# Complex linear attention: the per-chunk state update as one multiply-and-add per head, and the mask step in two parts

## The chip, the cores and the metric

One core of a Trainium2 chip. The metric is the device time of one launch in microseconds; the kernel before takes 1109.41 us (median of 3 runs, 1108.03 to 1109.7). TensorE is PE, VectorE DVE, ScalarE ACT, GpSimd POOL and SyncE SP in the profile.

## What is computed

Three stages run one after the other: a recurrent attention, a mixture of experts with one expert for each token, and a last layer. The change is in the attention. For each of 4 batches and 8 heads there is a complex state of 48 x 48 that decays by a complex factor and takes in a key-value product at each of 768 time steps:

```
for t in range(S):
    new_re = ar * S_re - ai * S_im
    new_im = ar * S_im + ai * S_re
    S_re, S_im = (new_re + kv, new_im)      # kv = k[t] (outer) v[t]
    y[:, :, t] = einsum('bhd,bhde->bhe', q[:, :, t], S_re)
```

The factors are normalized first (magnitude capped at 0.999, divided by the magnitude plus 1e-6), so magnitude, logarithm, angle, sine and cosine have to be computed for all of them. All arithmetic is fp32.

## The kernel before, in words

The sequence is cut in 6 tiles of 128 time steps (index i), and the 32 pairs of batch and head in 8 groups of 4 heads (index g). A step is one (i, g); there are 48 of them, and two more run out the pipeline. Within a tile the 128 time steps are 4 chunks of 32. The rotation by the phase has turned the complex state into 96 rows (48 cosine, 48 sine parts) that only need a real decay, so the state of one head is 96 x 48 and that of a group 96 x 192, with one decay factor for each row, head and chunk.

Every engine has its own hand-written list of the work of a step, and semaphores tie them. In step g:

- VectorE works on three groups at once. For the group two back it walks the state through the 4 chunks (`first_state`, line 640, then `kept` and `added` for j = 0 to 3): `kept` (line 645) multiplies the four heads' M[j] by the chunk's factors into a scratch tile T, `added` (lines 652, 654) adds the chunk's key-value product from PSUM (the banks KV) and writes M[j+1], or after the last chunk the new `state`. For the group one back it applies the masks to the scores (`masks`: two predicated copies out of PSUM, lines 621 and 625, each behind a memset of one element; the second one waits for the first). For the group to come it fades and rotates the keys (`faded`, `rotated`, lines 584, 593), for the present one it makes `carried_keys` (k3n, line 601) and `across` (line 610).
- In between, VectorE does one stage of the preparation of factors for half a tile (768 elements a row), by a cycle of four steps. Stage 0 (g = 1, 5): `flips` (539). Stage 1 (g = 2, 6): `square_sum` (518), and at the step's end `denominator` and `cap` (528, 533). Stage 2 (g = 3, 7): at its end `exact_den` and `tangent` (544, 547, 552). Stage 3 (g = 4, and g = 0 of the next tile): `log_ratio` (557), `log_decay` (563), and at its end `signed` (568). In even steps `reduced` (576) brings a batch's phase into range; it waits for ScalarE's rounding (366). The last seven steps of the last tile have no such stage.
- TensorE's step: turn q and k (line 781, PSUM TQ and TK), in odd steps the transposes for the gate (836) and `near` (762), the scores (793, PSUM SC), the two value products (820, 825, PSUM Y), in odd steps `phases` (754 to 756), in even ones `factors` (771), the logits (843) and last `key_values` (807), in odd steps then `onward` (766). `key_values` of step g waits until VectorE has finished the state in the same step (semaphore s_ok), since VectorE reads the banks KV up to then, and VectorE's next step can't add before `key_values` is done (kv_ok).
- ScalarE empties TQ and TK (407, 412), computes exponentials, square roots (340), logarithms (345 to 350), the reciprocal's start (355, `seed_turn`), arctangent (359), and sine and cosine (374 to 377) with a table load at each change of function. In even steps `steps_out` (400) reads the factors that TensorE made. The magnitude (340) follows it in stage 1, the angle (359) follows sine and cosine in stage 3.
- GpSimd fades and rotates the queries (295, 303), the latter after `trig` (377).

The order that the change edits is that of VectorE's step:

```
first_state; faded; kept 0; carried_keys; added 0; rotated; kept 1;
[square_sum | log_ratio]; added 1; [reduced]; kept 2; [log_decay];
added 2; [flips]; kept 3; masks; added 3; across; [rest of the stage]
```

Of the kernel before, what the change touches and what calls it, by code (L numbers as in the profile page):

```python
# [100 lines left out]
def attention(nc, q, k, v, a_re, a_im, moe_w_gate, moe_w_output_gate, cst, y_dram, lg, cmat, cvec):  # L101
    ctx = ExitStack()
    with ctx:
# [6 lines left out]
        def sem(name):  # L110
# [26 lines left out]
        T = sb("T", [C2, 2, GH, D])  # L137
# [12 lines left out]
                 "q_turned k_turned q_ev k_ev q2b_ok scored masked kv_ok m_ok t_ok s_ok y_ok y_out "  # L150
# [359 lines left out]
        def _(dve):  # L510
# [101 lines left out]
            def masks(i, g):  # L612
# [8 lines left out]
                nc.vector.copy_predicated(dst, m.bitcast(I32), src[:, :, 0::2]).then_inc(s["masked"], 1)  # L621
                wait(dve, s["masked"], G(2, i, g, -1))
# [19 lines left out]
            def kept(i, g, j):  # L642
                wait(dve, s["m_ok"], G(4, i, g, -8 + j + 1))
                wait(dve, s["s_ok"], G(1, i, g, -2))
                nc.vector.tensor_tensor(T[:, j % 2], M[:, g % 2, j], carried(g, CHUNKS + 1 + j), ALU.mult).then_inc(s["t_ok"], 1)  # L645

            def added(i, g, j):
                wait(dve, s["t_ok"], G(4, i, g, -8 + j + 1))
                wait(dve, s["kv_ok"], G(1, i, g, -1))
                new = KV[j // 2][0:C2, 0:GH * 2 * D].rearrange("c (h a d) -> c h a d", a=2, d=D)[:, :, j % 2]  # L650
                if j + 1 < CHUNKS:
                    nc.vector.tensor_tensor(M[:, g % 2, j + 1], T[:, j % 2], new, ALU.add).then_inc(s["m_ok"], 1)
                else:
                    nc.vector.tensor_tensor(group_state(g), T[:, j % 2], new, ALU.add).then_inc(s["s_ok"], 1)  # L654

            def step(i, g, static, more):
# [12 lines left out]
                if chain:  # L669
                    kept(i, g, 0)  # L670
                if prep:
                    carried_keys(i, g)
# [4 lines left out]
                if chain:  # L677
                    kept(i, g, 1)
                if stage == 1:
                    square_sum(*hf[:2])  # L680
                if stage == 3:
                    log_ratio(*hf[:2])
                if chain:
                    added(i, g, 1)
                if batch:
                    reduced(*batch)
                if chain:
                    kept(i, g, 2)
                if stage == 3:
                    log_decay(*hf[:2])  # L690
                if chain:
                    added(i, g, 2)
                if stage == 0:
                    flips(*hf[:2])
                if chain:
                    kept(i, g, 3)
                if live:
                    masks(i, g)
                if chain:
                    added(i, g, 3)  # L700
                if prep:
# [761 lines left out]
```

## Time and profile before

| what | value |
|---|---|
| runs, median (lowest to highest) | 1109.41 us (1108.03 to 1109.7) |
| profiled execution: its time / its span | 1109.09 us / 1107.3 us |
| attention, from the start to the first reduction on the logits | about 461 us |
| PE busy over the span | 1005.5 us (91%) |
| DVE busy over the span | 650.0 us (59%) |
| ACT busy over the span | 546.9 us (49%) |
| POOL busy over the span | 209.7 us (19%) |
| mean granted TensorE clock | 0.921 |

The span is the time from the first to the last instruction. Durations of instructions overlap on VectorE: one starts before the record of the one ahead of it has ended, so the distance from start to start is what an instruction costs, not its duration.

### The profile page before, as it was taken

To read this page: it belongs to the slowest core of one execution; us is meant where nothing else is said; L and a number is where in the kernel's file an instruction comes from. 1 tells how busy PE (TensorE), PEld (TensorE's weight loads), DVE (VectorE), ACT (ScalarE), POOL (GpSimd) and SP (SyncE) were. 2 spreads that over 40 slices of the span, in tenths; PEclk is the share of its full clock that TensorE was granted. 3 is DMA by queue.
4 is the path that set the end of the run, shared out by engine and by line. 5 is a ranking of instruction groups with operands and counts; after the bars stand their busy time and mean duration, and the time that the engine had idled before them with its cause. 6 is when DMAs were issued, how large, how long until landed. Compare 5 with 4: busy or idle time off the path is not lost. (4 is left out here: it accounts for less than half of the span.)

```text
span 1107.3 us, 27373 instructions
## 1 busy us (share of the span) xinstructions
PE 1005.5 (91%) x10480; PEld 865.6 (78%) x10481; DVE 650.0 (59%) x1373; ACT 546.9 (49%) x899; POOL 209.7 (19%) x193
## 2 busy tenths in 40 slices
PE   5878788788888788889999999999899999999997
PEld 3456666666666667679999999999788888888986
DVE  5578888889888888656555655556731212121210
ACT  7678767777777765225544555444622122122211
POOL 2222212131322212051011110000022122222222
PEclk9678877888878878799999999999999999999999
DMA  9423433333442311382332233030000000000000
GB/s 182 83 50 69 102 73 82 80 73 84 85 87 52 73 28 43 121 309 63 128 135 82 75 128 121 1 115 0 1 1 29 1 29 1 29 12 18 22 8 29
DMA packets 172050, 74.86 MB, mean 68 GB/s; under 512 B 152864, under 2 KB 165280, under 8 KB 171936
## 3 DMA queue, kind: packets, MB, share of 16 engines
q1 hardware_dynamic: 165408, 59.15, 21.3%
q0 software_dynamic: 3072, 9.44, 2.5%
q10 hardware_dynamic: 3456, 4.72, 1.2%
q8 instruction: 75, 1.23, 0.5%
q14 instruction: 39, 0.32, 0.1%
HBM read 63.86 MB, written 9.44 MB: 66 GB/s over the span
## 5 line engine op out<-in xcount | busy, mean ns | idle before, releaser
L1203 PE MATMUL B<-xT,W 128*128 x1488 | 171.4, 275 | 2.5 <-issue 2.4
L1203 PEld LDWEIGHTS B<-xT,W 128*128 128x128 f32 x1488 | 169.1, 192 | 3.0 <-issue 3.0
L1125 DVE TENSOR_TENSOR W2l<-W,W2h 128x768 fp32r<-128x768 f32 x124 | 113.2, 955 | 36.6 <-ACT W2h L1025 36.0
L1393 PE MATMUL L<-zT,high 128*128 128x512 f32 x324 | 126.2, 389 | 2.6 <-DVE low L1349 2.6
L1393 PE MATMUL L<-zT,low 128*128 128x512 f32 x324 | 126.2, 390 | 0.0
L1393 PE MATMUL L<-zT_low,high 128*128 128x512 f32 x324 | 126.2, 389 | 0.0
L1025 ACT ACTIVATE W2h<-W 128x768 fp32r x124 | 104.4, 847 | 34.0 <-PE B L1221 31.6
L303 POOL TENSOR_TENSOR qn<-qe,trig 128x384 f32<-128x384 f32 x48 | 62.0, 1291 | 244.1 <-ACT trig L377 239.8
L1301 POOL TENSOR_TENSOR h_low<-h_full,hz 128x512 fp32r<-128x512 f32 x36 | 46.4, 1290 | 312.6 <-ACT hz L1334 312.6
L1366 DVE TENSOR_TENSOR m<-L,m 128x512 f32<-128x512 f32 x36 | 24.9, 692 | 129.8 <-PE L L1393 128.5
L1334 ACT ACTIVATE hz<-h_full 128x512 fp32r<-128x512 f32 x36 | 22.8, 632 | 148.1 <-DVE h_full L1372 148.1
L1013 ACT ACTIVATE hid_h<-B 128x512 fp32r<-128x512 f32 x62 | 37.0, 598 | 111.6 <-PE B L1203 111.6
L1117 DVE SCALAR_TENSOR_TENSOR hid_l<-B,hid_h 128x512 fp32r<-128x512 f32 x62 | 42.8, 692 | 83.2 <-ACT hid_h L1013 83.2
L645 DVE TENSOR_TENSOR T<-M,fac 96x192 f32<-96x192 f32 x192 | 90.1, 469 | 2.4
L1221 PE MATMUL B<-W2h,hid_h 128*128 128x384 f32 x248 | 85.8, 346 | 0.1
L807 PE MATMUL KV<-vblk,k3n 64*96 64x96 f32 x768 | 55.3, 294 | 31.7 <-DVE state L654 31.7
L1221 PE MATMUL B<-W2l,hid_h 128*128 128x384 f32 x248 | 83.6, 337 | 0.0
L807 PEld LDWEIGHTS KV<-vblk,k3n 64*96 64x96 f32 x768 | 47.2, 197 | 46.6 <-issue 46.5
L1221 PE MATMUL B<-W2h,hid_l 128*128 128x384 f32 x248 | 83.4, 336 | 0.0
L1393 PEld LDWEIGHTS L<-zT,high 128*128 128x128 f32 x324 | 60.8, 188 | 15.2 <-issue 2.8
L1393 PEld LDWEIGHTS L<-zT,low 128*128 128x128 f32 x324 | 60.8, 188 | 12.7
L1393 PEld LDWEIGHTS L<-zT_low,high 128*128 128x128 f32 x324 | 60.8, 188 | 12.5
(178 smaller groups left out, 2023.9 us busy)
## 6 DMA issues: line engine op xcount, KB each, us to landing
W<-in_moe_w SPq DMA_DIRECT2D x16, 1536.0 KB, 9.4
are<-in_a_re SPq DMA_DIRECT2D x12, 384.0 KB, 4.0
aim<-in_a_im SPq DMA_DIRECT2D x12, 384.0 KB, 5.3
qin<-in_q SPq DMA_DIRECT2D x24, 192.0 KB, 3.2
kin<-in_k SPq DMA_DIRECT2D x24, 192.0 KB, 3.5
vin<-in_v SPq DMA_DIRECT2D x24, 192.0 KB, 3.2
vblk<-in_v SPq DMA_DIRECT2D x96, 48.0 KB, 2.4
attention_rows<-ysb ACTq DMA_DIRECT2D x24, 192.0 KB, 3.1
```

Source lines behind the costliest of these rows:

```text
L303: nc.gpsimd.tensor_tensor(qn[:, p], x, trig[:, h:h + GH], ALU.mult).then_inc(s["q_nat"], 1)
L645: nc.vector.tensor_tensor(T[:, j % 2], M[:, g % 2, j], carried(g, CHUNKS + 1 + j), ALU.mult).then_inc(s["t_ok"], 1)
L807: ins = nc.tensor.matmul(KV[a][0:C2, h * 2 * D:(h + 1) * 2 * D], k3n[at, p, h].rearrange("p c d -> p (c d)"), vblk[at, gg * GH + h].rearra ...
L1013: nc.scalar.activation(hid_h[:, p, half * 512:(half + 1) * 512], banks[2 * p + half][:], ACT.Relu).then_inc(s["hid_high_ok"], 1)
L1025: nc.scalar.activation(W2h[:, g], w2raw[:, bass.ds(base + g * GC, GC)], ACT.Copy).then_inc(s["w2_high_ok"], 1)
L1117: nc.vector.scalar_tensor_tensor(out=hid_l[:, p, at], in0=banks[2 * p + half][:], scalar=0.0, in1=hid_h[:, p, at], op0=ALU.max, op1=ALU.su ...
L1125: nc.vector.tensor_tensor(W2l[:, g], w2raw[:, bass.ds(base + g * GC, GC)], W2h[:, g], ALU.subtract).then_inc(s["w2_low_ok"], 1)
L1203: ins = nc.tensor.matmul(banks[2 * p + half][:, j % 4 * P:(j % 4 + 1) * P], W1[:, w, c * FF + j * P:c * FF + (j + 1) * P], xf[:, bass.ds(x ...
L1221: ins = nc.tensor.matmul(banks[4 + p][:, 0:DM], h_[:, p, j * P:(j + 1) * P], w_[:, g, at:at + DM], start=(j == 0 and k == 0), stop=(j == K ...
L1301: nc.gpsimd.tensor_tensor(h_low[:, j], h_full[:, u % 2], hz[:, j], ALU.subtract).then_inc(s["h_low"], 1)
L1366: nc.vector.tensor_tensor(m2[:], banks[1 + 3 * (u % 2)][:], m1[:], ALU.max).then_inc(s["m2_ok"], 1)
L1393: ins = nc.tensor.matmul(out_, stationary(a_, c), moving(b_, c), start=(c == 0 and k == 0), stop=(c == count - 1 and k == 2))
```

## The change

`kept` and `added` become one function. For each of the four heads one scalar_tensor_tensor multiplies M[j] of the head by its factor, which is now read as one value per row (a row scalar out of `fac`), and adds the key-value product from PSUM. The scratch tile T and the semaphore t_ok go. The mask step becomes `own_mask` and `over_mask`, with the last state update between them. `carried_keys` moves from ahead of the first update to ahead of the third, `square_sum` and `log_ratio` from between the multiply and the add of the second update to ahead of the first.

```diff
-        T = sb("T", [C2, 2, GH, D])
...
@@ -609,7 +608,7 @@
                 e = fac[:, h:h + GH, 0:CHUNKS].unsqueeze(3).broadcast_to([C2, GH, CHUNKS, HALF])
                 nc.vector.tensor_tensor(x[:, :, :, HALF:2 * HALF], x[:, :, :, 2 * HALF:3 * HALF], e, ALU.mult).then_inc(s["q2b_ok"], 1)
 
-            def masks(i, g):
+            def own_mask(i, g):
 
                 sm = SM[:, (g - 1) % 4]
                 wait(dve, s["scored"], G(1, i, g))
@@ -619,6 +618,12 @@
                 nc.vector.memset(mark[:], 0.0)
                 m = own.unsqueeze(1).broadcast_to([P, GH, 2, HALF])
                 nc.vector.copy_predicated(dst, m.bitcast(I32), src[:, :, 0::2]).then_inc(s["masked"], 1)
+
+            def over_mask(i, g):
+
+                sm = SM[:, (g - 1) % 4]
+                src = SC[:, 0:GH * 3 * HALF].rearrange("s (h x i) -> s h x i", h=GH, i=HALF)
+                dst = sm.rearrange("s h (x i) -> s h x i", i=HALF)
                 wait(dve, s["masked"], G(2, i, g, -1))
                 nc.vector.memset(mark[:], 0.0)
                 m = over.unsqueeze(1).broadcast_to([P, GH, HALF])
@@ -639,19 +644,17 @@
                 wait(dve, s["y_ok"], G(1, i, g, -3))
                 nc.vector.tensor_tensor(M[:, g % 2, 0], group_state(g), carried(g, CHUNKS), ALU.mult).then_inc(s["m_ok"], 1)
 
-            def kept(i, g, j):
+            def added(i, g, j):
+
+                h0 = (g - 2) % GROUPS * GH
                 wait(dve, s["m_ok"], G(4, i, g, -8 + j + 1))
-                wait(dve, s["s_ok"], G(1, i, g, -2))
-                nc.vector.tensor_tensor(T[:, j % 2], M[:, g % 2, j], carried(g, CHUNKS + 1 + j), ALU.mult).then_inc(s["t_ok"], 1)
-
-            def added(i, g, j):
-                wait(dve, s["t_ok"], G(4, i, g, -8 + j + 1))
                 wait(dve, s["kv_ok"], G(1, i, g, -1))
                 new = KV[j // 2][0:C2, 0:GH * 2 * D].rearrange("c (h a d) -> c h a d", a=2, d=D)[:, :, j % 2]
-                if j + 1 < CHUNKS:
-                    nc.vector.tensor_tensor(M[:, g % 2, j + 1], T[:, j % 2], new, ALU.add).then_inc(s["m_ok"], 1)
-                else:
-                    nc.vector.tensor_tensor(group_state(g), T[:, j % 2], new, ALU.add).then_inc(s["s_ok"], 1)
+                for h in range(GH):
+                    dst = M[:, g % 2, j + 1, h, :] if j + 1 < CHUNKS else state[:, h0 + h, :]
+                    ins = nc.vector.scalar_tensor_tensor(out=dst, in0=M[:, g % 2, j, h, :], scalar=fac[:, h0 + h, CHUNKS + 1 + j:CHUNKS + 2 + j],
+                                                         in1=new[:, h], op0=ALU.mult, op1=ALU.add)
+                ins.then_inc(s["m_ok"] if j + 1 < CHUNKS else s["s_ok"], 1)
 
             def step(i, g, static, more):
 
@@ -666,38 +669,32 @@
                     first_state(i, g)
                 if ahead:
                     faded(*following)
-                if chain:
-                    kept(i, g, 0)
-                if prep:
-                    carried_keys(i, g)
+                if stage == 1:
+                    square_sum(*hf[:2])
+                if stage == 3:
+                    log_ratio(*hf[:2])
                 if chain:
                     added(i, g, 0)
                 if ahead:
                     rotated(*following)
                 if chain:
-                    kept(i, g, 1)
-                if stage == 1:
-                    square_sum(*hf[:2])
-                if stage == 3:
-                    log_ratio(*hf[:2])
-                if chain:
                     added(i, g, 1)
                 if batch:
                     reduced(*batch)
+                if prep:
+                    carried_keys(i, g)
                 if chain:
-                    kept(i, g, 2)
+                    added(i, g, 2)
                 if stage == 3:
                     log_decay(*hf[:2])
-                if chain:
-                    added(i, g, 2)
                 if stage == 0:
                     flips(*hf[:2])
-                if chain:
-                    kept(i, g, 3)
                 if live:
-                    masks(i, g)
+                    own_mask(i, g)
                 if chain:
                     added(i, g, 3)
+                if live:
+                    over_mask(i, g)
                 if prep:
                     across(i, g)
                 if stage == 1:
```

## Rows read from the trace of the kernel before

**Rows 1.** Stretch, us; busy PE, PEld, DVE, ACT, POOL; PEclk; DMA; GB/s
```profile
240.00:300.00 60.00, 49.66 (x927) 37.77 (x927) 52.92 (x134) 44.89 (x80) 16.57 (x16) 0.80 0.39 81
```

**Rows 2.** Timeline of DVE, stage 3 of one cycle: start us, us, line, operation, [idle before]
```profile
250.57 0.35 DVE L640 TENSOR_TENSOR M<-state,fac 96x192 f32<-96x192 f32 x1
...
253.98 0.54 DVE L576 SCALAR_TENSOR_TENSOR phase<-whole,PH 128x384 f32<-128x384 f32 x1
...
255.58 0.34 DVE L652 TENSOR_TENSOR M<-T,KV 96x192 f32<-96x192 f32 x1
255.96 0.35 DVE L645 TENSOR_TENSOR T<-M,fac 96x192 f32<-96x192 f32 x1
256.24 0.29 DVE L621 COPY_PREDICATED SM<-mats,SC 128x128 f32<-128x128 int32 x1
...
256.57 0.23 DVE L625 COPY_PREDICATED SM<-mats,SC 128x64 f32<-128x64 int32 x1
...
256.70 0.34 DVE L654 TENSOR_TENSOR state<-T,KV 96x192 f32<-96x192 f32 x1
256.97 0.41 DVE L610 TENSOR_TENSOR QT<-QT,fac 96x256 f32<-96x256 f32 x1
```

**Rows 3.** Timeline of PE, from that state on
```profile
257.19 1.60 PE L807 MATMUL KV<-vblk,k3n 64*96 64x96 f32 x16 [1.71 <-DVE state L654]
...
265.96 0.92 PE L807 MATMUL KV<-vblk,k3n 64*96 64x96 f32 x16
...
269.82 1.53 PE L771 MATMUL LX<-mats,lm 128*96 128x9 f32 x16
```

**Rows 4.** Timeline of ACT, in stage 1 of that cycle and of the one before
```profile
237.61 0.94 ACT L340 ACTIVATE mag<-seed,tiny 128x768 f32<-128x768 f32 x1
...
246.54 0.83 ACT L355 ACTIVATE turn<-turn 128x768 f32<-128x768 f32 x1
...
272.92 0.94 ACT L340 ACTIVATE mag<-seed,tiny 128x768 f32<-128x768 f32 x1
```

**Rows 5.** Timeline of DVE: ends of stages 0, 1 and 2, and first_state two times
```profile
230.76 0.35 DVE L640 TENSOR_TENSOR M<-state,fac 96x192 f32<-96x192 f32 x1
...
238.58 0.96 DVE L528 TENSOR_TENSOR ratio<-turn,mag 128x768 f32<-128x768 f32 x1 [1.07 <-ACT mag L340]
...
247.40 0.96 DVE L544 SCALAR_TENSOR_TENSOR ratio<-ratio,turn 128x768 f32<-128x768 f32 x1 [0.98 <-ACT turn L355]
...
266.07 0.35 DVE L640 TENSOR_TENSOR M<-state,fac 96x192 f32<-96x192 f32 x1
```

**Rows 6.** DVE row-scalar operations: duration ns min/median/max, first and last start us
```profile
L1139 DVE SCALAR_TENSOR_TENSOR acc<-B,wm,acc x31: 617/618/619, 504.1 to 791.9; 128x384 f32 x31
L1132 DVE SCALAR_TENSOR_TENSOR wm<-saux,v_exp x31: 211/215/217, 503.7 to 790.1; 128x1 f32 x31
```

**Rows 7.** Timeline of DVE, around one row-scalar operation
```profile
640.04 1.83 DVE L1125 TENSOR_TENSOR W2l<-W,W2h 128x768 fp32r<-128x768 f32 x2 [1.01 <-ACT W2h L1025]
641.78 0.21 DVE L1132 SCALAR_TENSOR_TENSOR wm<-saux,v_exp 128x1 f32 x1
```

**Rows 8.** Groups of DVE in 90 to 440 us, by form: busy us, mean ns, idle before
```profile
L645 DVE TENSOR_TENSOR T<-M,fac 96x192 f32<-96x192 f32 x161 | 77.7, 483 | 1.8
L652 DVE TENSOR_TENSOR M<-T,KV 96x192 f32<-96x192 f32 x121 | 41.8, 345 | 1.8
...
L576 DVE SCALAR_TENSOR_TENSOR phase<-whole,PH 128x384 f32<-128x384 f32 x20 | 11.0, 548 | 7.0 <-ACT whole L366 7.0
```

**Rows 9.** Timeline of DVE, the end of the attention
```profile
442.68 0.34 DVE L654 TENSOR_TENSOR state<-T,KV 96x192 f32<-96x192 f32 x1
...
444.22 0.56 DVE L601 TENSOR_TENSOR k3n<-kn,tail 128x384 f32<-128x384 f32 x1 [0.21 <-PE KV L807]
...
452.13 0.34 DVE L654 TENSOR_TENSOR state<-T,KV 96x192 f32<-96x192 f32 x1
...
455.20 0.35 DVE L652 TENSOR_TENSOR M<-T,KV 96x192 f32<-96x192 f32 x1
```

More of the change, by code:

```diff
@@ L149, in attention @@
                  "whole_ok phase_ok abs_ok trig_ok near_ok e_ok next_ok tail_ok f_ok fac_ok qe_ok ke_ok q_nat k_nat k3_nat "
-                 "q_turned k_turned q_ev k_ev q2b_ok scored masked kv_ok m_ok t_ok s_ok y_ok y_out "
+                 "q_turned k_turned q_ev k_ev q2b_ok scored masked kv_ok m_ok s_ok y_ok y_out "
                  "xt_ok xt_out lg_ok lg_out y_st0 y_st1 tri_ok self_squared").split()
```

## The prediction, made before the change was built

> **What bounds the kernel now.** I first read the busy shares by stretch. In 60 us of the attention VectorE is busy for 52.9, ahead of TensorE (49.7) and ScalarE (44.9) [rows 1]. That invites the thought that VectorE is the bound and that every nanosecond taken from it or given to it shows. The end of the attention, near 461 us, is all that the change can move; what follows is the experts and the last layer, which it leaves alone and which start when the attention's logits are out.
>
> So the second view is the timeline, to see which wait ends last in each kind of step. The work repeats every four steps: from one first_state to the fourth after it are 35.31 us (266.07 less 230.76 [rows 5]). I followed one such cycle back through the engines, and it closes:
>
> 1. Stage 3 on VectorE, from its first_state at 250.57 to the end of the new state, 256.70 + 0.34 = 257.04: **6.47 us** [rows 2]. VectorE waits for nothing here, and TensorE waits for it: the key-value product starts at 257.19 after 1.71 us of idleness put down to that state [rows 3].
> 2. TensorE from there works without a pause through the whole of stage 0 and into stage 1, up to the end of the factors at 269.82 + 1.53 = 271.35: **14.31 us** [rows 3]. Its key-value product of stage 0, at 265.96, shows no wait, so VectorE's state of stage 0 isn't what it waits for.
> 3. ScalarE reads the factors, loads a table and makes the magnitude, ending at 272.92 + 0.94 = 273.86: **2.51 us** [rows 4].
> 4. ScalarE goes on without a pause (sine, cosine, evictions, three logarithms) to the seed of the reciprocal. In the cycle before, the magnitude ends at 238.55 and the seed at 247.37: **8.82 us** [rows 4].
> 5. VectorE, which had waited 0.98 us for that seed [rows 5], makes its three operations of stage 2 and starts stage 3, at 250.57: **3.20 us** [rows 2, 5].
>
> The sum is 35.31 us, the whole period. The reader is to see that VectorE's state updates stand in this ring **in one step of four only**. In stage 1 VectorE waits 1.07 us for the magnitude at the end, in stage 2 0.98 us for the seed [rows 5]; whatever it saves there it waits longer.
>
> **What one update costs.** Before, a multiply and an add over four heads, 345 ns each by record when nothing disturbs them (the adds' mean, with 121 of them) [rows 8]. From start to start an add out of PSUM takes 0.27 us (256.70 to 256.97) and a multiply 0.28 (255.96 to 256.24), so about 0.08 us of each record lies under the next instruction; where the next one reads the result it is 0.38 (255.58 to 255.96) [rows 2].
>
> Now four operations of 48 columns. No such operation is in the trace. The nearest are two kinds: row scalar, one column, 215 ns, and row scalar with a PSUM input and 384 columns, 618 ns [rows 6]. With an immediate and 384 columns out of PSUM it is 548 ns [rows 8]. Two row-scalar operations differ by 383 columns and 403 ns, 1.05 ns a column; so 48 columns make 215 + 47 x 1.05 = 264 ns by record. Of this about 0.08 us lies under the next instruction as elsewhere: **0.18 us from start to start**. Lower bound: the record of the row-scalar kind is 60 to 70 ns longer than that of the immediate kind (618 against 548), and if this part, the fetching of the scalar, were hidden behind the operation ahead when they follow closely, it would be 0.12. Against it: the one-column operation at 641.78 starts 1.74 us after the start of the pair of operations ahead, whose record is 1.83 long, so it follows on closely, and still has its full 0.21 [rows 7]. Upper bound: nothing overlaps, 0.264. I take 0.18: it is what every other distance in these rows makes of a record. An update of four heads then costs 0.72 us, against 0.27 + 0.28 = 0.55 without waits and up to 0.77 with both results awaited.
>
> The rows say that an operand in PSUM costs no more from start to start (0.27) than one in SBUF (0.28). The Trainium skill (Perfetto Trace Analysis, Optimizing Scalar/DVE Operations) gives a fixed part for each instruction of about 60 ns on SBUF and 125 ns on PSUM and advises larger operations where the engine is saturated, which speaks against this change. By its figures an update would go from 0.06 + 0.2 + 0.125 + 0.2 = 0.59 us to 4 x (0.125 + 0.05) = 0.70, an estimate; the trace disagrees on PSUM and agrees on the sign. The sum below needs none of it.
>
> **Part by part.** *Stage 3, in the ring.* Old, by distances: 6.47 us. New, from first_state: first_state 0.27, faded 0.27, log_ratio 0.87, update 0 at 0.72, rotated 0.47, update 1 at 0.72, reduced 0.47, carried_keys 0.47, update 2 at 0.72, log_decay 0.87, own mask 0.20, three heads of update 3 at 0.54, and the last head's whole record 0.265: 6.86 us. (0.87 and 0.47 are the distances of 768 and 384 columns, their records of 0.95 and 0.55 less 0.08; the own mask is its 0.29 less 0.08.) The updates cost 0.63 us more here; the masks give back 0.26 us: 0.13 because the second copy no longer waits for the first (the first takes 0.33 to the next start, though 0.20 would do), and 0.13 because the second copy now stands behind the state [rows 2]. TensorE is released 0.39 us later. Ten steps are of this kind (g = 4 of the tiles 0 to 4, g = 0 of the tiles 1 to 5): **+3.9 us**.
>
> *The other three stages* aren't in the ring, and I cost them at nothing; the covers are these. Stage 0: VectorE's state comes as TensorE gets there, but with POOL in its way. The multiplies' mean is 483 ns against 345 for the adds, 22 us over 161 of them [rows 8]; the excess falls on multiplies (two SBUF operands), none on adds (one in PSUM), and the new operations are of the adds' kind. In stage 0 some 0.4 us to 0.8 us of it goes, a part comes back at rotated, which stands there now. Stage 1: 1.07 us of waiting; from reduced to the state it is 0.3 us longer. Stage 2: 0.98 us, and some 1 us of POOL's blocking less. *The moved pieces*: carried_keys serves the key-value product of the next step, some 3 us away. Update 0 now waits for the product of the step before ahead of its first head, where carried_keys waited; log_ratio and square_sum stand ahead of it and cover that wait in stages 3 and 1. Their inputs from ScalarE are ready a microsecond earlier. No DMA moves; no queue but VectorE's is changed. The second mask is later by an update, but TensorE wants it only in its next scores.
>
> *The end.* In the last four steps (437.9 on) nothing of the factors is left, and VectorE and TensorE alternate: state, key-value product, next update. From the start of one state to the operation that waits for the product are 1.54 us (442.68 to 444.22) [rows 9], 1.2 us beyond the state's end. The new step is 0.265 + 1.21 + the work from update 0 to the last head. With rotated, carried_keys and own mask that is 5.3 against 5.04; the next is held by the scores, +0.2; the next, with three updates one right after the other (each pair waits 0.12), 4.6 against 4.2; and the last stretch to the last M, which TensorE waits for (452.13 to 455.20, 3.07 [rows 9]), 3.65. Together +1.5 us. The first steps of the last tile cancel: +0.3 for a state behind reduced, -0.3 for POOL's blocking.
>
> Sum: 3.9 + 1.5 = 5.4 us, less some tenths of cover that I can't see: **+5 us**. The profiled execution took 1109.09 us (span 1107.3 and 1.8 around it), 0.3 below the median of the runs; against the median I say 1114.5 us. A measurement of this kernel can tell about 0.2%, 2.2 us, from no change.
>
> **The rivals.** *A, the row scalar is hidden (the other side: faster).* If the fetch of the scalar overlaps, an operation costs 0.12 and an update 0.47. It decides in stage 3: 16 times 0.06 is 0.96 less, the ring is 0.57 shorter, ten times 5.7 us; the end goes from +1.5 to about -1.5. Time: 1102. The point from which it decides is a distance of 0.155 us, where stage 3 breaks even. For it: only the distance is unknown. Against it: the full record of [rows 7]. *B, VectorE's total is the bound.* Then POOL's blocking counts: per step the old updates cost (77.7 + 41.8 + 13.7, less 0.08 for each of 322, and 0.26 a step of waits) 2.9 us, the new ones 2.88, and 0.13 of mask waits goes: 46 steps give -6 us, 1103. For it: the 88% of [rows 1]. Against it: the waits of 1.07 and 0.98 us and the ring that closes without them. *C, no overlap among short operations.* At 0.264 stage 3 grows by another 1.34 us, stages 0 and 1 lose their cover: ten times 1.75, some 3 for the covers and 5 at the end: 1134. Against it: every distance in [rows 2]. *D, a cover elsewhere takes the 0.39 us*, or POOL's lost blocking brings the next trig or query rotation earlier: no change, 1109 to 1111.
>
> **How the numbers follow.** Forecast (1111.7 to 1121): 0.58. A and B together: 0.22. D: 0.11. C, whole or in part (above 1121): 0.09. The range should leave 2 in 10 out; it takes in the forecast, D and the nearer half of A and B: 1103 to 1122. Slower by over 0.2%: the forecast and C, less what of the forecast falls under 2.2 us, 0.62. Within: 0.16. Faster: 0.22.
>
> **What would show it.** Right: row-scalar operations of 96x48 with records of about 0.26 us and starts 0.18 apart; from first_state to the end of the state 6.9 us in stage 3; a four-step period of 35.7; VectorE's waits for magnitude and seed still there, the seed's longer; no record of an update beyond 0.27. Wrong: starts 0.12 apart with a shorter period (A); the waits for ScalarE gone (B); a period under 35.3 though stage 3 is longer, which would mean that the ring runs elsewhere.

## The result, and the profile after

The changed kernel takes 1102.41 us (median of 8 runs, 1100.46 to 1105.68) against 1108.72 us for the kernel before in the same session (8 runs, 1103.95 to 1112.24). The ratio is 0.9942 with a 95% interval of 0.9921 to 0.9963: **faster by 0.6%, about 6.4 us**, where I had forecast 5 us slower. The profiled execution has a span of 1100.2 us, 7.1 less than the one of before.

What I predicted of the new instructions can be read first. The changed kernel's DVE timeline, stage 3 and stage 0 of one cycle (start us, us, line, operation, [idle before]); the lines of before that answer to the first part are [rows 2]:

```profile
245.78 0.35 DVE L645 TENSOR_TENSOR M<-state,fac 96x192 f32<-96x192 f32 x1
...
249.06 0.54 DVE L575 SCALAR_TENSOR_TENSOR phase<-whole,PH 128x384 f32<-128x384 f32 x1
249.52 0.55 DVE L600 TENSOR_TENSOR k3n<-kn,tail 128x384 f32<-128x384 f32 x1
249.99 0.78 DVE L655 SCALAR_TENSOR_TENSOR M<-M,fac,KV 96x48 f32<-96x48 f32 x4
250.69 0.95 DVE L562 TENSOR_SCALAR lm<-mag 128x1536 f32<-128x1536 f32 x1
251.57 0.30 DVE L620 COPY_PREDICATED SM<-mats,SC 128x128 f32<-128x128 int32 x1
...
251.77 0.78 DVE L655 SCALAR_TENSOR_TENSOR state<-M,fac,KV 96x48 f32<-96x48 f32 x4
252.48 0.22 DVE L630 COPY_PREDICATED SM<-mats,SC 128x64 f32<-128x64 int32 x1
...
252.61 1.25 DVE L609 TENSOR_TENSOR QT<-QT,fac 96x256 f32<-96x256 f32 x1
253.79 0.94 DVE L567 SCALAR_TENSOR_TENSOR turn<-flip,ratio 128x768 f32<-128x768 f32 x1
254.66 0.74 DVE L645 TENSOR_TENSOR M<-state,fac 96x192 f32<-96x192 f32 x1
255.32 0.34 DVE L583 TENSOR_TENSOR ke<-kin,fade 128x192 f32<-128x192 f32 x1
255.59 0.78 DVE L655 SCALAR_TENSOR_TENSOR M<-M,fac,KV 96x48 f32<-96x48 f32 x4
256.29 0.66 DVE L592 TENSOR_TENSOR kn<-ke,trig 128x384 f32<-128x384 f32 x1
256.87 0.78 DVE L655 SCALAR_TENSOR_TENSOR M<-M,fac,KV 96x48 f32<-96x48 f32 x4
...
259.41 0.78 DVE L655 SCALAR_TENSOR_TENSOR state<-M,fac,KV 96x48 f32<-96x48 f32 x4
...
260.59 0.34 DVE L645 TENSOR_TENSOR M<-state,fac 96x192 f32<-96x192 f32 x1
```

An update of four heads takes 0.70 us from its start to the next operation (249.99 to 250.69), that is 0.175 for a head; I had said 0.72 and 0.18. Stage 3 goes from first_state at 245.78 to the end of the state at 252.55: 6.77 us, against 6.47 before and 6.86 forecast. So the terms that I took most trouble over were right. The whole moved the other way.

The ring of the prediction, measured for every cycle of both profiles (the nine that have all five parts):

| part | before | changed |
|---|---|---|
| 1. stage 3, first_state to the end of the state | 6.47 in all | 6.76 to 6.77 |
| 2. from there to the end of the factors on TensorE | 14.30 to 14.32 in seven, 14.42, 15.93 | 13.16 to 13.22 in four, 13.46 to 13.59 in three, 14.31, 14.34 |
| 3. to the end of the magnitude | 2.51 to 2.52 | 2.50 to 2.52 |
| 4. to the seed | 8.81 to 8.98 | 8.82 to 8.99 |
| 5. to the next stage 3 | 3.20 to 3.21 | 3.20 to 3.21 |
| period, mean of nine | 35.56 | 34.95 |

All of the gain within the cycles is in part 2. Of the 7.1 us between the two spans, the nine cycles hold 5.5. Another 2.5 lie ahead of the first of them (first_state of that stage 3 at 73.73 against 71.19). I don't count these as the change's: a kernel below that has the old code up to there and one instruction more (delay_stage2) has it at 70.84 in its profiled execution, and over all profiles of this document it lies between 68.8 and 73.7. The last steps give back 0.3 (from 393.78 to the first reduction on the logits at 461.67, 67.9 us, against 68.2), and another 0.6 are given back behind the attention, where both have the same code.

**What part 2 hid.** I had read it in one cycle, where the key-value product of stage 0 (265.96 [rows 3]) shows no wait. The same product in the cycle before and in the two after, PE timeline of the kernel before:

```profile
230.65 0.92 PE L807 MATMUL KV<-vblk,k3n 64*96 64x96 f32 x16 [1.04 <-DVE state L654]
...
301.45 0.92 PE L807 MATMUL KV<-vblk,k3n 64*96 64x96 f32 x16 [0.61 <-DVE state L654]
...
336.94 0.92 PE L807 MATMUL KV<-vblk,k3n 64*96 64x96 f32 x16 [1.17 <-DVE state L654]
```

In seven of ten cycles TensorE waits there for VectorE's state of stage 0, up to 1.17 us. In the cycle that I had read it was no different in effect. DVE timeline, the end of stage 0 in the cycle at 230 and in that one:

```profile
230.16 0.34 DVE L654 TENSOR_TENSOR state<-T,KV 96x192 f32<-96x192 f32 x1
...
265.48 0.34 DVE L654 TENSOR_TENSOR state<-T,KV 96x192 f32<-96x192 f32 x1
```

From the state's end to the product are 0.15 us (230.50 to 230.65) where TensorE waits, and 0.14 (265.82 to 265.96) where no wait is shown: there TensorE's earlier work merely ended at the moment of the release. Only in two cycles of ten does the product start later than that behind the state. TensorE's own work in part 2 takes longer or shorter with its granted clock: from 3.7 to 6.7 us of the stretch were at half speed, 1.2 GHz. The cycle at 222 and the one of the prediction (us, busy PE, PEclk, DMA share, GB/s):

```profile
221.74:236.03 14.29, 13.11 (x270) 0.87 0.36 68
257.05:271.35 14.30, 14.15 (x270) 0.79 0.19 38
```

A mean clock of 0.87 over 14.3 us is some 3.7 us at half speed, one of 0.79 some 6.0, and the stretch is as long in both. A stretch whose length doesn't follow the clock isn't TensorE's. What sets it is VectorE in stage 0, and there GpSimd stands in its way. The kernel before, DVE timeline and POOL timeline from the end of stage 3 on:

```profile
258.18 1.13 DVE L568 SCALAR_TENSOR_TENSOR turn<-flip,ratio 128x768 f32<-128x768 f32 x1 [0.80 <-ACT ratio L359]
259.24 0.74 DVE L640 TENSOR_TENSOR M<-state,fac 96x192 f32<-96x192 f32 x1
...
260.17 1.15 DVE L645 TENSOR_TENSOR T<-M,fac 96x192 f32<-96x192 f32 x1
...
264.33 0.75 DVE L645 TENSOR_TENSOR T<-M,fac 96x192 f32<-96x192 f32 x1
```
```profile
258.45 1.31 POOL L295 TENSOR_TENSOR qe<-qin,grow 128x192 f32<-128x192 f32 x1
259.98 1.12 POOL L303 TENSOR_TENSOR qn<-qe,trig 128x384 f32<-128x384 f32 x1 [0.22 <-PE TQ L781]
264.15 0.72 POOL L295 TENSOR_TENSOR qe<-qin,grow 128x192 f32<-128x192 f32 x1 [3.04 <-issue]
```

Each long record on VectorE (0.74 and 1.15 and 0.75 where 0.35 is usual) meets an operation of GpSimd and ends within 0.4 us of its end: 1.6 us of blocking in this step. In the changed kernel GpSimd's operations lie within 0.3 us of where they lay, counted from first_state of stage 3. Its POOL timeline:

```profile
252.57 1.01 POOL L302 TENSOR_TENSOR qn<-qe,trig 128x384 f32<-128x384 f32 x1 [8.52 <-ACT trig L376]
253.53 1.66 POOL L294 TENSOR_TENSOR qe<-qin,grow 128x192 f32<-128x192 f32 x1
255.49 1.04 POOL L302 TENSOR_TENSOR qn<-qe,trig 128x384 f32<-128x384 f32 x1 [0.30 <-PE TQ L778]
```

The DVE lines above show what they meet in stage 0: first_state still takes 0.74, rotated 0.66 for 0.55, the updates 0.78 for four, undisturbed. From first_state to first_state stage 0 takes 5.93 us instead of 6.83 (259.24 to 266.07 before). Of all 768 per-head operations the longest record is 261 ns, though their row scalar too is read from SBUF.

Not all of the blocking is gone. At the end of stage 3 `across` (line 609), which the longer updates and the second mask have pushed back from 6.40 to 6.83 us behind first_state, now starts beside GpSimd's rotation and takes 1.25 us for 0.41 before (256.97 [rows 2]); it is blocked so in all ten cycles. Before, VectorE waited there for the angle, 0.80 us ahead of `signed` (258.18); now `signed` (253.79) follows without a wait. So from first_state of stage 3 to that of stage 0 are 8.88 us (245.78 to 254.66) against 8.67 before (250.57 to 259.24), and stage 0 has to make up for that too. The Trainium skill (SBUF — State Buffer, Who interferes with whom) says that a VectorE instruction with two SBUF inputs contends with a GpSimd one that reads SBUF, and one with at most one SBUF input doesn't, outside VectorE's two-port modes; both kernels agree: multiplies out of SBUF 483 ns in the mean [rows 8], adds out of PSUM 345, and the new ones 252 throughout.

### The profile page after: what moved, and what is told of

Read it like the earlier page. It is cut to its first block and busy times, and to the rows that moved or that the text cites. A ratio compares the mean times of both kernels' runs of the same rounds, so it can differ in the third digit from the quotient of the medians.

```text
span 1100.2 us, 27569 instructions
## 1 busy us (share of the span) xinstructions
PE 998.4 (91%) x10480; PEld 862.8 (78%) x10481; DVE 650.6 (59%) x1757; ACT 546.6 (50%) x899; POOL 207.3 (19%) x193
## 5 line engine op out<-in xcount | busy, mean ns | idle before, releaser
L655 DVE SCALAR_TENSOR_TENSOR M<-M,fac,KV 96x48 f32<-96x48 f32 x576 | 112.0, 252 | 7.7 <-PE KV L804 7.5
L302 POOL TENSOR_TENSOR qn<-qe,trig 128x384 f32<-128x384 f32 x48 | 56.1, 1169 | 231.7 <-ACT trig L376 226.8
L804 PE MATMUL KV<-vblk,k3n 64*96 64x96 f32 x768 | 58.5, 307 | 36.1 <-DVE state L655 35.9
L804 PEld LDWEIGHTS KV<-vblk,k3n 64*96 64x96 f32 x768 | 49.7, 208 | 50.1 <-issue 50.1
```

What stands on the lines that cost most here:

```text
L302: nc.gpsimd.tensor_tensor(qn[:, p], x, trig[:, h:h + GH], ALU.mult).then_inc(s["q_nat"], 1)
L655: ins = nc.vector.scalar_tensor_tensor(out=dst, in0=M[:, g % 2, j, h, :], scalar=fac[:, h0 + h, CHUNKS + 1 + j:CHUNKS + 2 + j], in1=new[:, ...
L804: ins = nc.tensor.matmul(KV[a][0:C2, h * 2 * D:(h + 1) * 2 * D], k3n[at, p, h].rearrange("p c d -> p (c d)"), vblk[at, gg * GH + h].rearra ...
```

## The experiments

Medians are set against the kernel before in the same sessions (1108.7 to 1110.0 us). "Sum" below is part 1 plus part 2, first_state of stage 3 to the end of the factors; its shortest value among the nine cycles tells what the path through VectorE takes when TensorE's clock is kind. (In short_queries and hybrid_early the product of stage 0 finds the state ready in every cycle, so their sums are TensorE's.)

| kernel | ratio to before (95%) | part 1 | shortest part 2 | shortest sum |
|---|---|---|---|---|
| before | | 6.47 | 14.30 | 20.77 |
| changed | 0.9942 (0.9921 to 0.9963) | 6.77 | 13.16 | 19.92 |
| fused_only | 1.0008 (0.9990 to 1.0026) | 7.03 | 13.42 | 20.45 |
| split_only | 0.9978 (0.9959 to 0.9998) | 6.21 | 14.30 | 20.51 |
| pairs_order | 0.9941 (0.9920 to 0.9962) | 6.57 | 13.84 | 20.41 |
| delay_stage0 | 1.0079 (1.0049 to 1.0108) | 6.48 | 14.65 | 21.12 |
| short_queries | 0.9865 (0.9833 to 0.9897) | 6.47 | 13.29 | 19.76 |
| delay_stage2 | 0.9995 (0.9975 to 1.0015) | 6.47 | 14.31 | 20.78 |
| stage0_fused | 0.9935 (0.9915 to 0.9955) | 6.48 | 13.64 | 20.12 |
| delay_stage3_late | 0.9985 (0.9965 to 1.0006) | 6.71 | 13.67 | 20.38 |
| delay_stage3_early | 1.0022 (1.0004 to 1.0040) | 6.83 | 14.31 | 21.13 |
| hybrid | 0.9880 (0.9853 to 0.9906) | 6.21 | 13.51 | 19.73 |
| hybrid_early | 0.9968 (0.9951 to 0.9986) | 7.12 (6.33 once) | 12.98 | 20.09 |
| warm | 0.9955 (0.9938 to 0.9973) | 6.77 | 13.17 | 19.94 |

**fused_only.** The kernel before with the per-head update alone.

```diff
-                if chain:
-                    kept(i, g, 0)
...
-                wait(dve, s["t_ok"], G(4, i, g, -8 + j + 1))
+                wait(dve, s["m_ok"], G(4, i, g, -8 + j + 1))
...
+                for h in range(GH):
+                    ins = nc.vector.scalar_tensor_tensor(out=dst, in0=M[:, g % 2, j, h, :], scalar=..., in1=new[:, h], op0=ALU.mult, op1=ALU.add)
```

> Only the update is fused per head; the order of the step and the mask step stay as before. Theory 1 (the ring of four steps runs through VectorE in stage 0 as well as in stage 3): stage 3 from first_state to the end of the state grows from 6.47 to 7.03 us; in stage 0 carried_keys, which now stands where the first multiply stood, is blocked by GpSimd in its place, so that the stretch from the state of stage 3 to the factors stays at 14.2 to 14.5; the period grows from 35.3 to 35.9, the whole is 5 to 7 us slower. Theory 2 (the ring runs through TensorE in stages 0 and 1, as predicted): the same stage 3, and a stretch that follows TensorE's clock; also slower by 5 to 7. Theory 3 (VectorE's total with GpSimd's blocking is what counts): 22 us of blocking go from the multiplies, so it is no slower than before, at best 3 us faster.

Measured: no change, 1110.5 us. Stage 3 is 7.03 as said, but part 2 fell to 13.41 to 13.43 in five cycles where theory 1 had 14.2 or more: carried_keys ran ahead of GpSimd's rotation (0.54 us, unblocked) and only rotated met it (0.66). So fusing takes away 0.9 us in part 2 and adds 0.56 in part 1, and the end of the attention is longer too (from the last stage 3 to the first reduction 71.2 us against 67.9).

**split_only.** The kernel before with the masks in two parts and nothing else.

```diff
                 if live:
-                    masks(i, g)
+                    own_mask(i, g)
                 if chain:
                     added(i, g, 3)
+                if live:
+                    over_mask(i, g)
```

> Only the mask step is split: own mask, last add, second mask; multiply and add stay over four heads in the order of before. Theory 1: stage 3 6.21 instead of 6.47 us, the stretch from the state of stage 3 to the factors 14.05 instead of 14.31 where TensorE's clock allows it; period 34.8 to 35.0, the whole 3 to 5 us faster. Theory 2: only stage 3's 0.26 us, ten times: 2 to 3 us faster, the stretch at 14.3. Theory 3: 0.26 in each of 46 steps at most, and since only 0.13 of it is VectorE's own time, 6 us faster, with the waits for ScalarE gone or shorter.

Measured: 1106.25 us, a ratio whose interval ends just under 1. Stage 3 is 6.21 as theory 1 and 2 have it; part 2 stays at 14.31, so theory 1's further 0.26 didn't come. In its profile the nine cycles are longer in the mean than before (35.81 us against 35.56), so the little that the whole gained isn't in them. The profile shows something else. In four of nine cycles part 2 is 15.7 to 15.8. In one of them (split_only, PE timeline):

```profile
225.99 0.91 PE L764 MATMUL PH<-phase,mats 32*128 32x384 f32 x2
227.99 0.92 PE L815 MATMUL KV<-vblk,k3n 64*96 64x96 f32 x16 [1.09 <-DVE state L660]
228.84 1.20 PE L774 MATMUL LX<-lm,mats 128*128 128x384 f32 x2
229.83 1.06 PE L789 MATMUL TQ<-mats,qn 128*96 128x128 f32 x4
```

and its stretches around that (us, busy PE, PEclk, DMA share, GB/s):

```profile
226.00:228.00 2.00, 0.91 (x5) 1.00 0.00 0
228.00:229.00 1.00, 1.00 (x17) 1.00 0.00 0
229.00:230.00 1.00, 1.00 (x3) 0.67 0.08 16
230.00:232.00 2.00, 2.00 (x25) 0.50 0.00 0
```

TensorE waits 1.09 us for the state of stage 0, and soon after its granted clock falls to half, 1.2 GHz, in the middle of the work that leads to the factors: 1.4 us more. (A mean of 0.67 between 229 and 230 is a fall at 229.34, 1.35 us behind the start of the product.) The kernel before has one such cycle of nine (15.93), delay_stage0 five, delay_stage3_early two and delay_stage3_late one. All these products had waited over 1 us; other waits as long weren't followed by a fall (1.04 us at 230.65 before). The changed kernel, where this product waits 0.18 us at most, has none, nor have fused_only, pairs_order, stage0_fused, short_queries and both hybrids. A late state of stage 0 costs its wait, and now and then the clock on top.

**pairs_order.** The new order and the split masks, with the multiply and the add over four heads kept, one after the other.

```diff
-                    added(i, g, 0)
+                    kept(i, g, 0)
+                    added(i, g, 0)
```

> The new order and the split masks, but each update still as a multiply and an add over four heads, one right after the other. Theory 1: the multiplies have two SBUF operands and are blocked by GpSimd in stage 0 as before; stage 3 takes 6.5 to 6.6 us, the stretch to the factors 14.0 to 14.1, period 35.1 to 35.2, the whole 1 to 2.5 us faster than before and 4 to 5 slower than the changed kernel. Theory 2: stage 3 the same, the stretch by TensorE's clock, 13.2 to 14.3 as in the changed kernel, so about as fast as that one or a little faster. Theory 3: some 3 us faster than before.

Measured: 1102.74 us, as fast as the changed kernel. Stage 3 (6.57) and the shortest part 2 (13.84 for 14.0 to 14.1) are near theory 1, and the multiplies are blocked in stage 0 as before (one of 1.15 us), but the whole gained 7.3 us, about three times the 1 to 2.5 forecast and twice what 0.36 us a cycle make over ten. Its profiled execution took 1107.4 us, near the upper end of its runs (1100.87 to 1108.16), and starts its first stage 3 late (73.61), so the profile doesn't show where the rest is. What stands is that order and masks together give about as much without the fusing.

**delay_stage0** and **delay_stage2**, the kernel before with a memset of 384 columns on VectorE:

```diff
+                if stage == 0:
+                    nc.vector.memset(pad[:], 0.0)
                 if stage == 0:
                     flips(*hf[:2])
```
```diff
+                if stage == 2:
+                    nc.vector.memset(pad[:], 0.0)
                 if chain:
                     kept(i, g, 3)
```

> The kernel before with a memset of 384 columns (0.47 us from start to start) on VectorE ahead of flips in stage 0. Theory 1: VectorE is on the ring there: the stretch from the state of stage 3 to the factors is 14.75 instead of 14.31 in all cycles, period 35.75, the whole 4 to 5 us slower. Theory 2: TensorE is on the ring there: the stretch and the period don't move beyond 0.1 to 0.3 us, the whole 0 to 2 us slower. Theory 3: 5 us slower, but a delay of the same size in stage 2 would do the same.

> The kernel before with a memset of 384 columns (0.47 us) on VectorE in stage 2, ahead of the last multiply. Theory 1 (the ring runs through stages 3 and 0 on VectorE, and through ScalarE in stage 2): the wait for the seed of the reciprocal shrinks from 0.98 to about 0.5 us, the period stays, 0 to 1 us slower. Theory 3 (VectorE's total is the bound): as in stage 0, 4 to 9 us slower.

The memset turned out shorter than I had said, 0.30 us from start to start (record 378 ns). In stage 0 it costs 9 us (1119.03): the shortest part 2 is 14.65, up by 0.35, and five cycles are at 16.2, with the clock's fall described above. In stage 2 the same instruction costs nothing (1108.59), with periods of 35.32 to 35.33 in six cycles, 35.55 and 35.62 in two and 37.02 in one. The first shows that stage 0 is on the ring, though its 9 us are twice the 4 to 5 forecast. The second shows less than it was built for: the wait for the seed doesn't shrink but stays at 0.98. The records say why. delay_stage2, DVE timeline:

```profile
206.45 0.38 DVE L697 MEMSET pad<- 128x384 f32 x1
206.75 0.37 DVE L646 TENSOR_TENSOR T<-M,fac 96x192 f32<-96x192 f32 x1
...
209.18 0.96 DVE L545 SCALAR_TENSOR_TENSOR ratio<-ratio,turn 128x768 f32<-128x768 f32 x1 [0.98 <-ACT turn L356]
```

The multiply behind the memset takes 0.37 where the one in its place took 0.66 before: the memset passed the time in which GpSimd would have blocked it. So nothing was delayed in stage 2, and this run can't tell whether a real delay there, or VectorE's total, would count. delay_stage3_late, below, can.

**short_queries.** The kernel before, with GpSimd's work on the queries cut to one head of four. The other three heads' queries aren't computed.

```diff
-                nc.gpsimd.tensor_tensor(qe[:, p], qin[:, h:h + GH], grow[:, h:h + GH], ALU.mult)
+                nc.gpsimd.tensor_tensor(qe[:, p, 0:1], qin[:, h:h + 1], grow[:, h:h + 1], ALU.mult)
...
-                nc.gpsimd.tensor_tensor(qn[:, p], x, trig[:, h:h + GH], ALU.mult)
+                nc.gpsimd.tensor_tensor(qn[:, p, 0:1], x, trig[:, h:h + 1], ALU.mult)
```

> The kernel before, with GpSimd's fading and rotation of the queries done for one head of the four (the other three heads' queries are left at zero or at what stood there), so that GpSimd is busy for about a quarter of the time. Everything on VectorE, TensorE and ScalarE is as before. Theory 1 (GpSimd's blocking of the multiplies in stage 0 lies on the ring): the multiplies' mean falls from 483 to 345-390 ns, stage 0 from 6.8 to 5.3-5.8 us, the shortest stretch from the end of stage 3's state to the factors from 14.31 to 13.1-13.4 us, the rest by TensorE's clock; 6 to 10 us faster with the mask and the order of before. Theory 2 (TensorE alone sets that stretch): no change of the stretch, 0 to 1 us.

Measured: 1092.58 us, 15 to 17 less. The multiplies' mean is 367 ns, stage 0 takes 5.6 us in most cycles, part 2 is 13.29 to 13.81 in eight cycles. Nothing on VectorE was changed but what it collides with. But not all of the gain can be put down to the blocking: GpSimd's shorter work can bring the rotated queries to TensorE sooner, and the runs' mean granted clock is 0.927 to 0.934, against 0.906 to 0.921 for the kernel before in the same session, and these shares aren't separated. The surplus over the forecast is in the start-up (the first stage 3 at 68.81), in part 5 (2.90 instead of 3.20, since `exact_den` was blocked too) and in the end.

**stage0_fused.** The kernel before, fused in stage 0 alone.

```diff
+                fused[0] = stage == 0
                 if chain:
                     first_state(i, g)
```

> The kernel before, with the per-head update in stage 0 alone (a quarter of the steps); order, masks and all other steps as before. Theory 1 (the gain of fusing is that VectorE's updates no longer meet GpSimd in stage 0): stage 3 stays at 6.47 us, the shortest stretch from its state to the factors falls from 14.31 to 13.4-13.5 us, the period to 34.4-34.6 where TensorE runs at full clock for long enough and 35.2 elsewhere, 5 to 8 us faster than before. Theory 2 (prediction: TensorE sets that stretch): no change. Theory 3: a quarter of the change's gain, 1 to 2 us.

Measured: 1101.06 us, ratio 0.9935: the gain of the whole change, from a quarter of its steps and with neither the new order nor the new masks. stage0_fused, DVE timeline and POOL timeline in stage 0:

```profile
219.46 0.54 DVE L601 TENSOR_TENSOR k3n<-kn,tail 128x384 f32<-128x384 f32 x1
219.93 0.77 DVE L671 SCALAR_TENSOR_TENSOR M<-M,fac,KV 96x48 f32<-96x48 f32 x4
220.63 0.65 DVE L593 TENSOR_TENSOR kn<-ke,trig 128x384 f32<-128x384 f32 x1
221.21 1.59 DVE L671 SCALAR_TENSOR_TENSOR M<-M,fac,KV 96x48 f32<-96x48 f32 x8
```
```profile
219.28 1.59 POOL L303 TENSOR_TENSOR qn<-qe,trig 128x384 f32<-128x384 f32 x1 [0.23 <-PE TQ L801]
```

GpSimd now takes the longer record (1.59), and VectorE's loss behind first_state is 0.1 us, in rotated.

**delay_stage3_late** and **delay_stage3_early.** The same memset in stage 3, behind or ahead of `reduced`.

```diff
+                if stage == 3:
+                    nc.vector.memset(pad[:], 0.0)
                 if chain:
                     kept(i, g, 3)
```
```diff
+                if stage == 3:
+                    nc.vector.memset(pad[:], 0.0)
                 if batch:
                     reduced(*batch)
```

> The kernel before with a memset of 384 columns (0.47 us) on VectorE in stage 3, behind reduced (ahead of the last multiply). Two paths lead from stage 3 to the key-value product of stage 0: A over reduced, sine and cosine, angle, signed and VectorE's stage 0; B over the state and TensorE. If A sets the pace: stage 3 is 6.93 us, the stretch behind it shrinks to 13.85, their sum stays 20.78 in most cycles, 0 to 2 us slower. If the state of stage 3 is on the ring, as the prediction had it: the sum is 21.25 in every cycle, the period 35.8, 4.5 to 6 us slower.

> The same memset in stage 3, ahead of reduced. Path A and path B are both delayed: sum of stage 3 and the stretch behind it 21.25 us in every cycle, period 35.8, 4.5 to 6 us slower, whichever of the two sets the pace. If it were no slower than the late one, the phase would not be on the ring.

Late: part 1 grows to 6.71, and part 2 shrinks to 14.07 to 14.09 in three cycles, a sum of 20.78 to 20.80, the one of before; in two it even falls to 20.38; in three, where TensorE's clock is low for 6 us, the sum is 20.9; in the first it is 22.39, with the clock's fall behind a late state. The whole isn't slower (1108.47). This delay is real (0.24 us of VectorE's time in stage 3, and the wait for the angle shrinks from 0.80 to 0.57), so it also shows that VectorE's total isn't the bound. Early: the sum is 21.13 to 21.20 in all but the first two cycles (22.73 and 22.75, with the clock's fall), the whole 0.2% slower (1111.22), where 4.5 to 6 us were forecast and 0.36 us a cycle would give 3.6 over ten. So two paths lead out of stage 3, and in the kernel before the slower one is A: reduced, sine and cosine, angle, `signed`, and VectorE's stage 0. The state of stage 3, which TensorE waits for, was not on the ring in most cycles.

**warm.** The changed kernel with six more matrix products on TensorE in its waits of stage 3. They write a bank that has been read, and their result is used nowhere.

```diff
+            def warm(i, g, count):
+                wait(pe, s["q_ev"], G(1, i, g, 1))
+                for _ in range(count):
+                    nc.tensor.matmul(TQ[:, 0:3 * P], ...)
...
+                if stage == 3:
+                    warm(i, g, 3)
                 if live:
                     key_values(i, g)
```

> The changed kernel, with six matrix products of 384 columns more on TensorE in stage 3, in its waits (three ahead of the logits, three ahead of the key-value product; they write the bank TQ after it has been read, and their result is used nowhere). Theory: in the changed kernel the longer stretches (13.6 and 14.3 us against 13.2) are those in which TensorE's granted clock is at half for longer, and it fell while TensorE waited in stage 3. If the products keep the clock up, the stretch is 13.2 us in every cycle, the period 34.6, 2 to 4 us faster than the changed kernel. If the clock falls all the same, or the products delay the logits: no faster, up to 4 us slower.

Measured: 1102.96 us, no faster than the changed kernel. The granted clock is full throughout part 2 in seven of nine cycles, and part 2 is 13.17 to 13.57 there. In the two others the clock falls 0.7 and 0.9 us behind the start of the product of stage 0, which had waited 1.60 us, and they take 14.8. The products move the fall, they don't remove it. That part 2 is 13.17 at full clock as it is with 3.2 us at half shows that VectorE's path sets 13.17.

**hybrid** and **hybrid_early.** The changed kernel, with multiply and add over four heads, interleaved as before, in stage 3 and in the steps without a stage.

```diff
+                if chain and stage in (3, None):
+                    return step_pairs(i, g, prep, live, ahead, following, batch, hf, stage)
```

where `step_pairs` is `first_state; faded; kept 0; carried_keys; added 0; rotated; kept 1; [log_ratio]; added 1; [reduced]; kept 2; [log_decay]; added 2; own_mask; kept 3; added 3; over_mask; across; [signed]`, and in hybrid_early `reduced` stands ahead of `kept 1`.

> Changed kernel, but in stage 3 and in the steps without a stage each update is a multiply and an add over four heads, interleaved as before (split masks kept); in stages 0, 1 and 2 it is fused per head as in the change. Theory 1: stage 3 from first_state to the state's end is 6.21 instead of 6.76 us, stage 0 stays at 5.9; the period is 34.2 to 34.5 us where the path over phase, angle and stage 0 sets it and 35.0 to 35.3 where TensorE at half clock does; with the end 3 to 5 us faster than the changed kernel. Theory 2 (fusing helps wherever it stands): slower than the changed kernel, since it gives back the fusion in a quarter of the steps and in the end.

> As hybrid, with reduced moved up in stage 3 and in the steps without a stage: it stands behind rotated, 2.0 us after first_state instead of 3.4. Theory 1: the phase, and with it sine, cosine, angle and signed, come about 1.1 us sooner, so that stage 0 starts sooner and the path through VectorE falls under TensorE's: period 33.7 to 35.0, by TensorE's clock, 2 to 4 us faster than hybrid. If the path doesn't run over the phase and the angle: the same as hybrid.

hybrid takes **1094.83 us, ratio 0.9880 (0.9853 to 0.9906)**, and beats the kernel before and the changed one. Stage 3 is 6.21, stage 0 5.9, the period 34.27 to 34.49 in seven cycles, 34.62 and 35.55 in the others. That is some 7 us better than the changed kernel, where 3 to 5 were forecast. Of the 5.8 us between their two profiles 3.7 lie in the nine cycles (a mean period of 34.54 against 34.95) and 2.1 in the last steps (66.2 against 68.2 us). The multiplies of stage 3 aren't blocked there (348 ns in the mean), since GpSimd is idle at that time, and `across` ends before GpSimd's rotation starts at 250.71. hybrid, DVE timeline:

```profile
243.78 0.35 DVE L646 TENSOR_TENSOR M<-state,fac 96x192 f32<-96x192 f32 x1
...
250.06 0.41 DVE L610 TENSOR_TENSOR QT<-QT,fac 96x256 f32<-96x256 f32 x1
251.40 1.13 DVE L568 SCALAR_TENSOR_TENSOR turn<-flip,ratio 128x768 f32<-128x768 f32 x1 [0.93 <-ACT ratio L359]
252.45 0.74 DVE L646 TENSOR_TENSOR M<-state,fac 96x192 f32<-96x192 f32 x1
```

From first_state to first_state these are 8.67 us, as in the kernel before. hybrid_early was to be faster still and isn't (1105.11): stage 3 grows to 7.12 us in eight of nine cycles. Its DVE and POOL timelines, in one of them:

```profile
146.99 1.14 DVE L665 TENSOR_TENSOR T<-M,fac 96x192 f32<-96x192 f32 x1
```
```profile
146.92 1.00 POOL L303 TENSOR_TENSOR qn<-qe,trig 128x384 f32<-128x384 f32 x1 [7.25 <-ACT trig L377]
```

The sine and cosine come sooner, GpSimd starts its rotation sooner, in the middle of the state update of stage 3, and the last multiply there is blocked in turn, 1.14 us for 0.35. The path over the phase was shortened and the blocking was moved onto the state.

## Why the prediction was wrong

**The step that failed is the second of the ring**: "TensorE from there works without a pause … so VectorE's state of stage 0 isn't what it waits for". I read it in the cycle of 250.57 to 286, one of three in ten where the view puts no wait ahead of the product. Nothing was to spare even there: the product starts 0.14 us behind the state, as where it waits. And in the cycle ahead of it, from which I took part 4, the wait is there, 1.04 us at 230.65. The sum closed to the hundredth, since path A and TensorE at half clock happened to take the same 14.31 us. A sum that closes shows that the parts join, not that each part is bound by the engine that is busy in it. From it followed the price of nothing for stage 0, which I justified with a block of "0.4 to 0.8 us" that "goes"; it is 1.1 us less blocking (1.6 to 0.5), 0.3 us more of updates and 0.1 less of masks, and it stood on the ring.

**The first step was right in size and wrong in place.** The 0.39 us of stage 3 came as 0.30. But delay_stage3_late shows that 0.24 us at that place cost nothing in the kernel before. In the changed kernel the longer stage 3 counts in another way than I had it: it pushes `across` onto GpSimd's rotation, and stage 0 starts 0.2 us later (8.88 for 8.67). hybrid takes both back, and its shortest sum is 19.73 for 19.92.

**The cost of an operation was right**: 0.175 us from start to start for 0.18 forecast, record 252 ns for 264. It rested on two row-scalar records and the distance of 0.08 that all others had. The rival of 0.12 is out, the one of 0.264 as well. **The waits**: for the magnitude 0.63 (1.07 before), for the seed 1.94 (0.98), as stages 1 and 2 off the ring should show. **The end** was forecast at +1.5 and is +0.3 in these two profiles; fused_only has +3.3 and split_only -3.4 there, so a single pair of profiles doesn't settle this term.

**The rivals.** A has the measured time (1102), and by luck: its condition, starts 0.12 us apart and a shorter stage 3, is not met. B had the sign and nearly the time (1103), for a reason that delay_stage3_late refutes: 0.24 us more of VectorE's time in stage 3 cost nothing, so its total doesn't bound. It was right that GpSimd's blocking is what changes hands. The test that I had written down, "a period under 35.3 though stage 3 is longer, which would mean that the ring runs elsewhere", is what the profile shows.

**Open.** That pairs_order is as fast as the changed kernel, while its shortest sum is 0.5 us longer, isn't explained; so it isn't shown either that fusing, among the parts of the change, is needed for the gain, only that in stage 0 it suffices. Where the clock falls differs from cycle to cycle, and all kernels spread by 0.3 to 0.8% between runs; one profile for each doesn't average over that. How much of the 6.4 us is path A and how much the fall of the clock after a late state (one cycle of nine before, 1.6 us longer than the usual 35.3, none after) can't be told from single profiles either.

## What to carry to other kernels

Before a ring of waits is read as a ring, look at the same joint in every cycle: a part whose length doesn't change while its engine's clock does is set by something else. Count an operation's inputs by where they lie as well as its columns: with GpSimd at work beside it, a slower VectorE operation with one input in PSUM can beat a shorter one with two in SBUF, but only in the steps where GpSimd runs. And fuse or reorder step by step: fusing in a quarter of the steps gave the whole gain, and taking the fusing back in stage 3 and in the last steps gave as much again. Look then at what the change pushes onto the neighbour: `across` met GpSimd once it came 0.4 us later.

## What the runs showed of the hardware

The granted clock of TensorE fell 1.35 us after the start of a key-value product that had waited 1.09 us, in the midst of dense work, and made that stretch 1.4 us longer. With six extra products in stage 3 it stayed full through part 2 in seven of nine cycles, and in the two others it fell inside it. A memset of 384 columns takes 378 ns by record and 0.30 us from start to start, less than the 0.55 and 0.47 of a two-input operation of that size.
